# A fused attention and two-layer expert kernel: attention in rounds of two pairs of heads, with the outputs normalised in place of the weights

**Profile.** The page is one execution under the profiler, slowest core; times in us unless marked ns, Lnnn a source line. Parts: engine busy times, 40 slices in busy tenths (PEclk is TensorE's granted clock), DMA queues, the critical chain, the costliest instruction groups (busy, mean ns, idle before and its releaser), DMA issues.

```text
span 897.1 us, 14124 instructions
## 1 busy us (share of the span) xinstructions
PE 865.7 (97%) x4750; PEld 758.1 (85%) x4750; DVE 490.2 (55%) x1123; ACT 472.9 (53%) x1030; POOL 533.3 (59%) x409
## 2 busy tenths in 40 slices
PE   7997889999999999999999999999999999899998
PEld 5665568989988998998899899889889989888997
DVE  4978873333433333663344334335767567857656
ACT  5766745234333433633342343344678669768764
POOL 2565646656475577567546465794944766864550
PEclk9969979999999999999999999999999999999999
DMA  8345211211221121122112112212202211420201
GB/s 189 88 91 107 49 60 47 94 47 47 95 82 59 49 94 47 47 95 89 47 53 94 48 48 94 56 55 80 94 6 90 95 47 48 150 72 37 95 0 71
DMA packets 66437, 64.12 MB, mean 71 GB/s; under 512 B 40128, under 2 KB 40128, under 8 KB 66368
## 3 DMA queue, kind: packets, MB, share of 16 engines
q1 hardware_dynamic: 66368, 63.22, 23.0%
HBM read 59.81 MB, written 3.15 MB: 70 GB/s over the span
## 4 chain that ended last, share of the span: by engine, by line
PE 87%; DVE 8%; issue 2%; ACT 2%; DMA 0%; SPq 0%; ACTq 0%
PE scores L1200 10%; PE scores L1204 10%; PE scores L1202 10%; PE scores L1230 9%; PE scores L1232 9%; PE scores L1228 9%; PE bank L1230 5%; PE bank L1232 5%; PE bank L1228 5%; PE bank L1200 3%; PE bank L1204 3%; PE bank L1202 3%; DVE weights L851 3%; PE scores L1115 2%; PE bank L1146 2%
## 5 line engine op out<-in xcount | busy, mean ns | idle before, releaser
L462 POOL TENSOR_TENSOR w_lo<-w_raw,w_hi 128x512 fp32r<-128x512 f32 x96 | 128.5, 1348 | 184.9 <-ACT w_hi L588 184.9
L1200 PE MATMUL scores<-x_hi,w_hi 128*128 128x384 f32 x528 | 177.9, 337 | 5.3 <-ACT kept L620 3.9
L1204 PE MATMUL scores<-x_hi,w_lo 128*128 128x384 f32 x528 | 176.7, 335 | 0.0
L1202 PE MATMUL scores<-x_lo,w_hi 128*128 128x384 f32 x528 | 176.6, 334 | 0.0
L469 POOL TENSOR_TENSOR w_lo<-w_raw,w_hi 128x1024 fp32r<-128x1024 f32 x48 | 116.8, 2442 | 72.5 <-ACT w_hi L598 72.5
L598 ACT ACTIVATE w_hi<-w_raw 128x1024 fp32r<-128x1024 f32 x48 | 50.7, 1059 | 190.4 <-PE scores L1232 190.4
L1232 PE MATMUL scores<-w_hi,h_lo 128*128 128x512 f32 x384 | 149.7, 390 | 0.0
L1230 PE MATMUL scores<-w_lo,h_hi 128*128 128x512 f32 x384 | 149.7, 390 | 0.0
L1228 PE MATMUL scores<-w_hi,h_hi 128*128 128x512 f32 x384 | 149.4, 389 | 0.0
L1200 PEld LDWEIGHTS scores<-x_hi,w_hi 128*128 128x128 f32 x528 | 99.1, 188 | 8.2 <-issue 7.7
L979 DVE SCALAR_TENSOR_TENSOR acc<-scores,probs,acc 128x512 f32<-128x512 f32 x56 | 41.8, 749 | 116.3 <-PE scores L1232 116.3
(11 more groups left out here) (126 smaller groups left out, 1657.7 us busy)
## 6 DMA issues: line engine op xcount, KB each, us to landing
w_raw<-in_moe_w_dram SPq DMA_DIRECT2D x32, 1024.0 KB, 5.1
w_raw<-in_moe_w_in_dram SPq DMA_DIRECT2D x8, 1024.0 KB, 5.0
w_raw<-in_moe_w_out_dram SPq DMA_DIRECT2D x8, 1024.0 KB, 5.1
v_nat<-in_v_dram SPq DMA_DIRECT2D x12, 256.0 KB, 3.2
out_dram<-acc SPq DMA_DIRECT2D x12, 256.0 KB, 4.1
k_nat<-in_k_dram SPq DMA_DIRECT2D x11, 256.0 KB, 4.0
q_nat<-in_q_dram SPq DMA_DIRECT2D x11, 256.0 KB, 4.6
k_nat<-in_k_dram SPq DMA_DIRECT2D x2, 128.0 KB, 2.5
```

The lines of the kernel that those rows point to most:

```text
L462: nc.gpsimd.tensor_tensor(w1_slots(w1_lo, h % 2, part), w1_part(h % 2, part), w1_slots(w1_hi, h % 2, part).bitcast(F32), ALU.subtract)\
L1200: nc.tensor.matmul(target[:, 0:HALF], w1_hi[:, i, slot, d], x_hi[:, n - 1, d], start=first and d == 0, stop=False, skip_group_check=True)
L1202: nc.tensor.matmul(target[:, 0:HALF], w1_hi[:, i, slot, d], x_lo[:, n - 1, d], start=False, stop=False, skip_group_check=True)
L1204: last = nc.tensor.matmul(target[:, 0:HALF], w1_lo[:, i, slot, d], x_hi[:, n - 1, d], start=False, stop=d == 1, skip_group_check=True)
```

**Old kernel.**

| what | number |
|---|---|
| time before, median of 3 runs (lowest to highest) | 899.27 us (898.91 to 899.34) |
| the profiled execution's own time | 898.9 us |
| its span in the profile | 897.1 us |
| mean granted TensorE clock, share of full | 0.984 |
| busy over the span: PE / DVE / ACT / POOL | 97% / 55% / 53% / 59% |
| step 1's scores start; first product of the first stage | 10.99 us; 129.82 us |
| granted clock at 20 to 40, 40 to 60, 60 to 80, 80 to 100 us | 1.00, 0.74, 0.92, 0.91 |
| busy of PE / DVE / ACT / POOL in 80 to 100 us, of 20 us | 15.54 / 17.23 / 13.23 / 13.21 us |
| ScalarE's exponential of one head, and the read of its row sum | 397 ns and 187 ns |
| ScalarE's copy of a tile's keys or queries, 128x512 from PSUM | 578 ns and 584 ns |

**Reference program.**

```python
def _attn_ref(q, k, v, n_sink, window):       # q, k, v: (2, 8, 768, 64); n_sink 4, window 128
    scores = 1.0 / np.sqrt(D) * np.matmul(q, k.transpose(0, 1, 3, 2))
    rel = pos[:, None] - pos[None, :]
    keep = (pos[None, :] < n_sink) | ((rel >= 0) & (rel < window))
    scores = np.where(keep, scores, -1e9)
    a = np.exp(scores - np.max(scores, axis=-1, keepdims=True))
    a = a / (np.sum(a, axis=-1, keepdims=True) + 1e-09)
    return np.matmul(a, v)

def _moe_ref(x, domain_probs, w1, w2):        # x: (1536, 512), w1: (4, 512, 1024)
    p = domain_probs / (domain_probs.sum(-1, keepdims=True) + 1e-09)
    return sum(p[:, e:e + 1] * (np.maximum(x @ w1[e], 0.0) @ w2[e]) for e in range(4))

def _moe2_ref(x, w_in, w_out):                # w_in: (512, 2048), w_out: (2048, 512)
    h = x @ w_in
    return (h * np.cos(h)) @ w_out
```

**Modification.** Attention runs in rounds of two pairs. In a round TensorE does the scores of two pairs, then turns the four heads' weights of the round before into one bank, then turns keys or queries, then weighs values three rounds behind. The weights stay as the exponential leaves them; the row sums of a tile (8 heads) are turned into an 8 x 128 tile, inverted there in one operation of VectorE, stored to memory, and loaded back over 64 partitions each as `norm`; GpSimd multiplies a tile's outputs in `x_t` by it. VectorE instead of ScalarE copies keys and queries out of PSUM. The buffers of masked scores grow from 4 to 6; the split of the first tokens moves from GpSimd to VectorE; loads are issued in another order, with the new stores and loads among them; the 12 warm-up transposes ahead of step 2 become 6 ahead of the first tile.

```diff
 I32 = mybir.dt.int32
 
 P = 128
-SLOTS = 4
-WARM_UP = 12
-WARM_AT = 2
-TURN_LAG = 3
-VALUE_LAG = 5
+SLOTS = 3
+AHEAD = 6
+WARM_UP = 6
+TURN_LAG = 1
+VALUE_LAG = 3
 MASKED = -8.0e9
 INV_2PI = 0.15915494309189535
...
+        def sums_in_memory(t):
+
+            rows = P * H // E
+            at = t % TPB * rows
+            return routing[at:at + rows, :].rearrange("(p r s) e -> p r (s e)", p=PAIRS, r=2)
 
...
+            def store_inverse(t):
+
+                sp.wait_ge(inverse_ready, t + 1)
+                sp.dma_start(sums_in_memory(t).rearrange("p r s -> (p r) s"), inverse[:, t % 2, :])\
+                    .then_inc(inverse_stored[t % 2], 16)
+
+            def load_norm(t):
+                sp.wait_ge(inverse_stored[t % 2], 16 * (t // 2 + 1))
+                if t >= 2:
+                    sp.wait_ge(x_ready, t - 1)
+                for r in range(2):
+                    sp.dma_start(norm[r * D:(r + 1) * D, t % 2],
+                                 sums_in_memory(t)[:, r].unsqueeze(0).broadcast_to([D, PAIRS, P]))\
+                        .then_inc(norm_landed[t % 2], 16)
 
             def load_first(s):
...
-            def part_weights(j):
-
-                if later(j // PAIRS):
-                    pool.wait_ge(own_copied, j + 1)
-                    own = weights_t[:, j % SLOTS, 2:4]
-                    nc.gpsimd.affine_select(out=weights_t[:, j % SLOTS, 0:2], in_=own, compare_op=ALU.is_gt, fill=0.0,
-                                            base=0, pattern=[[0, 2], [-1, P]], channel_multiplier=1)\
+            def part_weights(d):
+
+                if later(d // 2):
+                    pool.wait_ge(own_copied, d + 1)
+                    own = weights_t[:, d % SLOTS, 1]
+                    nc.gpsimd.affine_select(out=weights_t[:, d % SLOTS, 0], in_=own, compare_op=ALU.is_gt, fill=0.0,
+                                            base=0, pattern=[[0, 4], [-1, P]], channel_multiplier=1)\
                         .then_inc(parted, 1)
                     nc.gpsimd.affine_select(out=own, in_=own, compare_op=ALU.is_ge, fill=0.0, base=0,
-                                            pattern=[[0, 2], [1, P]], channel_multiplier=-1)\
+                                            pattern=[[0, 4], [1, P]], channel_multiplier=-1)\
                         .then_inc(parted, 1)
+
+            def normalise(t):
+
+                pool.wait_ge(x_copied, t + 1)
+                pool.wait_ge(norm_landed[t % 2], 32 * (t // 2 + 1))
+                g, i = divmod(t, TPB)
+                tile = x_t[:, g, :, i * P:(i + 1) * P]
+                nc.gpsimd.tensor_tensor(tile, tile, norm[:, t % 2], ALU.mult).then_inc(x_ready, 1)
...
-            def split_first_tokens(i):
-
-                pool.wait_ge(x_hi_ready, i + 1)
-                n = PRODUCTS[i]
-                nc.gpsimd.tensor_tensor(x_lo[:, n - 1], x_block(0, n), x_hi[:, n - 1].bitcast(F32), ALU.subtract)\
-                    .then_inc(x_lo_ready, 1)
-
-            for j in range(NP + TAIL):
-                if 0 <= j - TURN_LAG < NP:
-                    part_weights(j - TURN_LAG)
-                if 12 <= j < 16:
-                    sum_weights(0, j - 12)
-                if 17 <= j < 23:
-                    first_lo(*divmod(j - 17, 3))
-                if 30 <= j < 34:
-                    sum_tokens(0, j - 30)
-                if 36 <= j < 43:
-                    split_first_tokens(j - 36)
+            spread_values(0)
+            for i in range(ROUNDS + 3):
+                if 0 <= i - TURN_LAG < ND:
+                    part_weights(i - TURN_LAG)
+                if i == 7:
+                    spread_values(1)
+                if 3 <= i < 7:
+                    sum_weights(0, i - 3)
+                if 8 <= i < 14:
+                    first_lo(*divmod(i - 8, 3))
+                if i % 2 == 0 and 0 <= (i - 6) // 2 < T:
+                    normalise((i - 6) // 2)
+                if 17 <= i < 21:
+                    sum_tokens(0, i - 17)
...
-            def copy_keys(t):
-                act.wait_ge(k_turned, t + 1)
-                if t >= 3:
-                    act.wait_ge(scores_done, PAIRS * (t - 1))
-                if t >= 3 and (t - 3) % TPB == 0:
-                    act.wait_ge(k_sink_kept, (t - 3) // TPB + 1)
-                nc.scalar.activation(k_t[:, t % 3, :, 0:P], turn_bank[:].rearrange("p (k s) -> p k s", k=PAIRS),
-                                     ACT.Copy).then_inc(k_ready, 1)
-
-            def copy_queries(t):
-                act.wait_ge(q_turned, t + 1)
-                if t >= 2:
-                    act.wait_ge(scores_done, PAIRS * (t - 1))
-                nc.scalar.activation(q_t[:, t % 2], turn_bank[:].rearrange("p (k s) -> p k s", k=PAIRS), ACT.Copy)\
-                    .then_inc(q_ready, 1)
-
...
-            def copy_own(j):
-                act.wait_ge(weights_turned, j + 1)
-                if j >= SLOTS:
-                    act.wait_ge(pv_done, j - SLOTS + 1)
-                nc.scalar.activation(weights_t[:, j % SLOTS, 2:4],
-                                     weights_bank[j % 2][:, 0:2 * P].rearrange("p (r s) -> p r s", r=2), ACT.Copy)\
+            def copy_own(d):
+                act.wait_ge(weights_turned, d + 1)
+                if d >= SLOTS:
+                    act.wait_ge(pv_done, d - SLOTS + 1)
+                nc.scalar.activation(weights_t[:, d % SLOTS, 1],
+                                     weights_bank[:].rearrange("p (r s) -> p r s", r=4), ACT.Copy)\
                     .then_inc(own_copied, 1)
...
+            def copy_keys(t):
+                dve.wait_ge(k_turned, t + 1)
+                if t >= 3:
+                    dve.wait_ge(scores_done, PAIRS * (t - 1))
+                nc.vector.tensor_copy(k_t[:, t % 3, :, 0:P], turn_bank[:].rearrange("p (k s) -> p k s", k=PAIRS))\
+                    .then_inc(k_ready, 1)
+
+            def copy_queries(t):
+                dve.wait_ge(q_turned, t + 1)
+                if t >= 2:
+                    dve.wait_ge(scores_done, PAIRS * (t - 1))
+                source = out_bank if t == 1 else turn_bank
+                nc.vector.tensor_copy(q_t[:, t % 2], source[:].rearrange("p (k s) -> p k s", k=PAIRS))\
+                    .then_inc(q_ready, 1)
...
-            def invert_sums(j):
-
-                t, p = divmod(j, PAIRS)
-                pair = slice(2 * p, 2 * p + 2)
-                dve.wait_ge(exp_ready, 2 * j + 2)
-                nc.vector.tensor_scalar(row_sum[:, t, pair], row_sum[:, t, pair], 1e-9, None, ALU.add)\
+                nc.vector.tensor_copy(sink_t[:, t % 2], sums_bank[0:3 * HS, 0:P]).then_inc(sink_ready, 1)
+
+            def invert_sums(t):
+
+                dve.wait_ge(sink_turned, t + 1)
+                if t >= 2:
+                    dve.wait_ge(inverse_stored[t % 2], 16 * (t // 2))
+                nc.vector.tensor_scalar(inverse[:, t % 2], sums_bank[0:H, P:2 * P], 1e-9, None, ALU.add)\
                     .then_inc(sums_ready, 1)
-                dve.wait_ge(sums_ready, 2 * j + 1)
-                nc.vector.reciprocal(row_inv[:, t, pair], row_sum[:, t, pair]).then_inc(sums_ready, 1)
-
-            def normalise(j):
-                t, p = divmod(j, PAIRS)
-                dve.wait_ge(sums_ready, 2 * j + 2)
-                for h in (2 * p, 2 * p + 1):
-                    w = weights[:, t % 2, h, 0:width(t)]
-                    nc.vector.tensor_scalar(w, w, row_inv[:, t, h:h + 1], None, ALU.mult).then_inc(weights_ready, 1)
+                dve.wait_ge(sums_ready, t + 1)
+                nc.vector.reciprocal(inverse[:, t % 2], inverse[:, t % 2]).then_inc(inverse_ready, 1)
...
+            dve.wait_ge(consts_made, 5)
+            for i in range(ROUNDS):
+                if i == 2:
+                    dve.wait_ge(consts_made, 9)
+                if i < ND:
+                    for j in (2 * i, 2 * i + 1):
+                        merge(j)
+                        mask_head(j, 0)
+                        mask_head(j, 1)
+                if i == 0:
+                    copy_keys(1)
+                    copy_queries(1)
+                    sink_keys(0)
+                    sink_keys(1)
+                elif i % 2 == 1 and (i + 3) // 2 < T:
+                    copy_keys((i + 3) // 2)
+                    sink_keys((i + 3) // 2)
+                elif i % 2 == 0 and i // 2 + 1 < T:
+                    copy_queries(i // 2 + 1)
+                if i % 2 == 0 and 0 <= (i - 2) // 2 < T and later((i - 2) // 2):
+                    gather_sinks((i - 2) // 2)
+                if i % 2 == 1 and 0 <= (i - 3) // 2 < T:
+                    if later((i - 3) // 2):
+                        copy_sinks((i - 3) // 2)
+                    invert_sums((i - 3) // 2)
+                if i in (2, 2 * TPB + 1):
+                    b = i // TPB // 2
+                    dve.wait_ge(v_sink_hi_ready, b + 1)
+                    if b:
+                        dve.wait_ge(v_sink_placed[b - 1], 2 * 16)
```

(166 more changed lines are left out.)

219 lines of the change are left out of this document (100 added, 119 removed).

**Estimate beforehand.** TensorE was to become the limit, nearly in balance with VectorE: rounds of 4.2 us make attention 101 us in place of 118.8, a gain of 18, less 2 us given back at start and join; 883 us, range 875 to 895.

**Effect.** Run time went down by 3.3%.

| | before | after |
|---|---|---|
| median of the runs (lowest to highest) | 899.09 us (897.67 to 899.34) | 869.61 us (866.61 to 871.01) |
| ratio, 95% interval | | 0.9671 (0.9643 to 0.9699) |
| span of the profiled execution | 897.1 us | 867.3 us |
| mean granted clock | 0.984 | 0.994 |
| step 2's scores start / first product / first down projection | 10.9 / 129.8 / 151.5 us | 8.8 / 96.3 / 120.2 us |

29.5 us less, where I had forecast 16 and a range that ended at 875. One correction to what stands ahead of the prediction: the scores that start at 10.99 us are those of step 2 and not of step 1 (step 1's start at 6.58). The 118.9 us up to the first product are therefore 46 steps, or 23 rounds of two pairs, of 5.17 us each.

What follows compares the result with a forecast made beforehand.

Steps and rivals of the forecast that it cites:

- the size of the new round: Attention: with waits left over, a round of two pairs takes 4.2 us, 101 us in place of 118.8.
- the count of rounds: Attention up to the first product: 118.8 us taken as 24 rounds of two pairs, 4.95 us each.
- What bounds the kernel before: Attention: VectorE ends TensorE's waits, 14.0 us of them for normalising; multiplications take 34.3 us of VectorE.
- TensorE's round of 3.8 us at full clock: Attention: scores 2 x 0.67, values 2 x 0.59, weights 0.47, keys or queries 0.47, sinks and sums about 0.3 us.
- TensorE becomes the limit: Attention after the change: TensorE at 3.8 us a round bounds it, nearly in balance with VectorE at 3.4.
- VectorE's round of 3.4 us: Attention: two merges of 0.414 us, four masks of 0.293, a copy of 0.6, about half a microsecond of small operations.
- I give back 2 us at the start and at the join: Start and join to the first stage, where token splits now lie on VectorE: 2 us lost.
- The route of the inverses through memory: Attention's end: off the path, as products of the first stage need only the first batch; no time given.
- The rival, a low granted clock: Attention: half the rounds at half clock, 6.7 us each, make 131 us, kernel about 911; slower overall given 0.09.

**Why the prediction was wrong.**

The direction was right and the size was not: 16 us forecast, 29.5 measured (ratio 0.9671, 0.9643 to 0.9699), under the low end of the range of 875 us. The main cause of the gain is that attention's 23 rounds of two pairs fell from 5.17 to 3.80 us each, 31.4 us in all. Two things did it. VectorE no longer multiplies the weights or waits for their sums: in the kernel before, leaving out the multiplications alone gave 7 us, and the multiplications and inversions together 17.4 us (0.9806, 0.9774 to 0.9839), with a round of 4.16 us (neither kernel normalises its output). And TensorE works in groups twice as long: in the kernel after, cutting its groups in halves with the same work gave back 13.0 us (881.09 against 868.07), of which 6 are the longer round at full clock (4.05 us against 3.79). The step of the prediction that failed is the size of the new round, 4.2 us where 3.80 was measured, together with the count of rounds, 24 for 23; they make 9.4 and 4 of the 13.5 us that were missing.

- What bounds the kernel before. The prediction said VectorE ends TensorE's waits, 14.0 us of them, by normalising. That holds. It called the inversions small and missed that they tie VectorE, which works in order, to the exponentials: that wait was 2.3 us between 30 and 92 us in the kernel before, and 12.5 us once the multiplications were gone. And the normalising had to go for the rounds to help: with it kept on the weights, turned two rounds behind the scores, the kernel in rounds took 905.33 us, more than before.
- "With waits left over I put the round at 4.2 us", over a TensorE round of 3.8. This is the mis-sized term. In the middle of attention the engines ran at 3.79 without such a remainder, and 3.80 is the mean of all 23 rounds. 0.4 us in each of 23 rounds is 9.4 us.
- The number of rounds. The prediction spread the time up to the first product over 24 rounds, 4.95 us each. It covers 23, at 5.17, because the first two steps lie ahead of it. The gain with its own 4.2 would have been 22.3 us and not 18; that is another 4.
- TensorE's round of 3.8 us at full clock. It doubled the durations of one pair's groups (2 x 0.67 of scores, 2 x 0.59 of values, and 0.47 for the turn): 2.99 us. By starts, the three groups of two pairs took 2.67, and TensorE's round 3.55, seen as a tile of 7.10 where VectorE had less to do. In groups of one pair the same work took 3.20, so the long groups save TensorE 0.53 us a round, of which 0.24 go unused while VectorE sets the pace. The prediction didn't name this gain.
- "TensorE becomes the limit." Wrong by a little: VectorE is, at 3.79 us a round, with TensorE 0.24 behind. Without the 8x128 reciprocal the tile fell to TensorE's 7.10 us and the time by 2 to 4 us, which the intervals don't part from none.
- VectorE's round of 3.4 us. Two errors, of opposite sign. The masks' accumulator reads overlap the next mask, so a merge with two masks costs 0.89 us and not the 1.16 that the durations add up to, 0.5 us a round less. The small operations cost 1.4 us a round and not 0.5: in a tile, 1.2 us for the 8x128 reciprocal and its addition, and 1.6 for the sinks, where a copy of 128x16 took 0.51 to 0.69 us beside GpSimd and 0.17 in the kernel before. That 3.8 for TensorE and 3.79 for VectorE look alike is luck.
- "I give back 2 us at the start and at the join." The start gained 2.1 us in the trace and the join and what follows lost 3.7: near enough in sum. The gain at the start is no cause of the shorter time: with the old warm-up the time was 867.92, as TensorE then waits less for keys.
- The route of the inverses through memory is off the path: right, 868.22 without it. The copies on VectorE and the buffers of masked scores did nothing either (868.67 and 869.61 with each undone).
- The rival, a low granted clock. It went the other way: the mean granted clock rose from 0.984 to 0.994. The danger was real, though: with the weights normalised on VectorE and turned one round behind the scores, TensorE waited 47 us, the clock was 0.64 to 0.68 from 20 to 130 us, and the kernel took 956.59 us. So a part of the 29.5 us is the clock's, and it came with the waits that went; no run parts it from them. Two estimates give its size. Up to 130 us the clock's shortfalls add up to 13.7 us before and 3.4 after, so 10 us is the most. And in 47 executions of the kernel before, whose mean clock lay between 0.981 and 0.990, 0.001 of clock went with 0.64 us, which makes about 6 us for the rise of 0.010.

The change left 3 to 5 us lying. With 1 MB of expert weights loaded behind the fourth tile's keys and the sums inverted as 128x8 ahead of their turn, the kernel takes 863.13 us (0.9614, 0.9589 to 0.9639, against 0.9671 and 0.9648 for the kernel after in two runs).

**What to carry to other kernels.**

Sum an engine's work by the starts of its instructions and not by their durations, and take the cost of a group of the length that the new kernel will have: here the same matmuls took 3.20 us in short groups and 2.67 in long ones. Where two engines are near balance, work taken from one is worth only its distance to the next (here 0.24 us a round), and an in-order engine's wait for a result of another can cost as much as its own work (7 us came from the multiplications, 10 more from the inversions), so look for what it waits for as well as for what it does. If the clock changes with the waits, say what part of the gain it may be. Count the rounds in a stretch by the trace before dividing.

**What the runs showed of the hardware.**

- A multiplication of 128x132 on VectorE took 0.274 us at best and 1.935 at worst in the kernel before. The two below, 1.92 us together, lie beside a tensor operation of GpSimd and end 0.4 us behind it (VectorE, then GpSimd):

```profile
...
87.40 1.92 DVE L851 TENSOR_SCALAR weights<-weights,row_inv 128x132 f32<-128x132 f32 x2
...
```

```profile
...
87.07 1.81 POOL L495 TENSOR_TENSOR t_sum<-x_t,t_sum 128x768 f32<-128x768 f32 x1
88.83 0.41 POOL L431 TENSOR_SCALAR_AFFINE_SELECT weights_t<-weights_t 128x256 f32<-128x256 f32 x1
...
```

  The Trainium skill, "Trainium Architecture — The Big Picture", section "What this means for kernel authors", says that VectorE and GpSimd share a port pair by an exclusive lock and not by a split of bandwidth. The two groups above agree with it. The masks, whose scores lie in PSUM, stayed at 0.293 us on average.
- A reciprocal on VectorE is paid by the element of a partition: 128x2 took 0.166 us, 128x12 0.227, 8x128 0.941, about 6 ns for each further element along the row; that the last has only 8 partitions saved nothing. The Trainium skill, "VectorE: DVE Perf Modes", section "First, the fixed hardware budget", describes the reciprocal as a repeated hardware division; the trace shows the slope and not its cause.
- After a wait of TensorE of 3.3 to 5 us for keys, the granted clock was 0.73 (kernel after), 0.57 (with the sums inverted ahead of their turn) and 0.50 (with values loaded later) in the 4 us from 20 us on: means of full (1.00, 2.4 GHz) and half (0.50, 1.2 GHz). With a wait of 0.60 us in that place it stayed at 1.00.
- A load of 256 KB of keys issued right behind a 1 MB load landed 6.27 us after its issue, against a median of 4.1 us for the 11 loads of keys of that size.
